# Fused attention, gated value and Fourier mixing on one core: engines write the first operands, four S on empty banks, gate products ahead of the last sums, first unfolds on GpSimd

### What is the reference?

```python
# hashed attention: B, H, S, D = 2, 8, 768, 64; 6 hash bits
mask = q_bucket[:, :, :, None] == k_bucket[:, :, None, :]      # buckets: signs of q @ proj, k @ proj
scores = np.where(mask, scale * q @ k.T, -1e9)
attn = exp(scores - max); attn /= attn.sum(-1) + 1e-9
x = attn @ v                                    # -> (2, 768, 512)
# gate and value: causal convolution along the sequence, 5 taps a channel
gate = sigmoid(sum_k conv_w[k] * x shifted by K-1-k)
x = (gate * (x @ w_val)) @ w_out
# Fourier mixing and feed-forward
mixed = real(fft(fft(x, axis=1), axis=2))
u = x + mixed
un = (u - mean) / sqrt(var + 1e-6)
out = u + maximum(un @ w_ch1, 0) @ w_ch2        # 512 -> 2048 -> 512
```

### Which lines change?

- The first head's four high rows of the operands are written by ScalarE, VectorE and GpSimd in place of four DMAs; the hash bits of the first head are taken in halves; the first loads on the DMA queue are put in another order, and the third and fourth q/k tiles are split two units later.
- The first hash products and the third and fourth S take bank pairs 4 and 6, which the turned probabilities use only later.
- The first four gate products are made before the last sums of attention, and the first two folds before the last convolution.
- The three unfolds of the first block move from VectorE to GpSimd, between the folds of the second batch; ScalarE copies them back before it splits the spectra, and the six chunks of the feed-forward's weights come after the spectra.

In the diff the bodies of `hi_gv`, `lo_gv` and `gate_value`, which only moved up, are left out.

```diff
 FIRST = -5
-HASH_1 = 3
+HASH_1 = 4
+FIRST_BANKS = {("first", 0): 4, ("first", 1): 6, ("s", 2): 4, ("s", 3): 6}
 RING = 2
...
-    uses = [("first", 0), ("first", 1)]
+    uses = []
     for i in range(FIRST, UNITS):
-        if 0 <= i + S_LEAD < UNITS:
+        if 0 <= i + S_LEAD < UNITS and ("s", i + S_LEAD) not in FIRST_BANKS:
             uses.append(("s", i + S_LEAD))
...
-            return 128 * (n // SETS + 1) - (32 if n % SETS == 0 else 0)
+            return 128 * (n // SETS + 1) - (96 if n % SETS == 0 else 0)
...
-            def stack_hi(n):
-                s, hi = n % SETS, bits(qk_hi[n % 2][:, :])
+            def stack(n):
+                s, hi, lo = n % SETS, bits(qk_hi[n % 2][:, :]), bits(qk_lo[n % RAWS][:, :])
                 sp.wait_ge(qk_hi_ready, n + 1)
...
                 sp.dma_start(bits(a2q[s][0:D, :]), hi[0:D, :]).then_inc(set_loaded[s], 16)
-            def stack(n):
-                s, lo = n % SETS, bits(qk_lo[n % RAWS][:, :])
-                stack_hi(n)
                 low_qk_wait(sp, n)
...
             load_qk(1)
-            stack_hi(0)
+            sp.dma_start(ident[:, :], ident_in).then_inc(ident_loaded, 16)
+            sp.wait_ge(first_lo, 1)
+            sp.dma_start(bits(a2k[0][0:D, :]), bits(qk_lo[0][D:P, :])).then_inc(set_loaded[0], 16)
+            stack(1)
             load_v(0)
-            sp.dma_start(ident[:, :], ident_in).then_inc(ident_loaded, 16)
+            stack_bits(1)
             load_qk(2)
             load_qk(3)
-            stack(1)
             load_v(1)
-            stack_bits(1)
             for m in range(2):
...
                     load_v(n + 1)
-                if i % (2 * T) == 11 and 0 < pair + 2 < NPAIR and i > 0 or i == 1:
-                    stack(2 if i == 1 else 2 * (pair + 2))
+                if i % (2 * T) == 11 and 0 < pair + 2 < NPAIR and i > 0 or i == 2:
+                    stack(2 if i == 2 else 2 * (pair + 2))
                 if i % (2 * T) == 4 and 0 < pair + 1 < NPAIR:
                     stack_bits(2 * (pair + 1))
-                if i % (2 * T) == 5 and 1 < pair + 1 < NPAIR or i == 2:
+                if i % (2 * T) == 5 and 1 < pair + 1 < NPAIR or i == 3:
                     stack(2 * (pair + 1) + 1)
...
                 if i == FIRST:
+                    pool.wait_ge(qk_hi_ready, 1)
+                    for dst, rows in ((a1k, slice(D, P)), (a2q, slice(0, D))):
+                        pool.tensor_tensor(dst[0][rows, :], bits(qk_hi[0][rows, :]), ones[rows, 0:1].to_broadcast([D, S]),
+                                           ALU.mult).then_inc(first_rows, 1)
+                    pool.wait_ge(first_rows, 4)
                     scale_qk(2)
...
                     scale_qk(2 * (pair + 2) + 1)
-                if i % (2 * T) == 9 and 1 < pair + 2 < NPAIR or i == 0:
-                    lo_qk(2 if i == 0 else 2 * (pair + 2))
-                if i % (2 * T) == 11 and 1 < pair + 2 < NPAIR or i == 1:
-                    lo_qk(3 if i == 1 else 2 * (pair + 2) + 1)
+                if i % (2 * T) == 9 and 1 < pair + 2 < NPAIR or i == 2:
+                    lo_qk(2 if i == 2 else 2 * (pair + 2))
+                if i % (2 * T) == 11 and 1 < pair + 2 < NPAIR or i == 3:
+                    lo_qk(3 if i == 3 else 2 * (pair + 2) + 1)
...
                 pool.tensor_tensor(w1_lo[:, at_], w1_raw[:, at_], bits(w1_hi[:, at_]), ALU.subtract).then_inc(w1_split, 1)
+            def unfold_first(t):
+                pool.wait_ge(u_step, 2 * (t + 1))
+                up, down, twice = y[:, t * C + CH:(t + 1) * C], y[:, t * C:t * C + CH], un[:, t * C:(t + 1) * C]
+                pool.tensor_tensor(twice[:, 1:CH + 1], up, down, ALU.add).then_inc(unfold_step, 1)
+                pool.tensor_tensor(twice[:, C - 1:CH:-1], up[:, 0:CH - 1], down[:, 0:CH - 1], ALU.subtract).then_inc(unfold_step, 1)
+                pool.tensor_tensor(twice[:, 0:1], up[:, CH - 1:CH], down[:, CH - 1:CH], ALU.subtract).then_inc(unfold_step, 1)
+                pool.wait_ge(unfold_step, 3 * (t + 1))
+                pool.sem_inc(unfolded, 1)
...
                     lo_fold(b, k)
+                    if b == 1 and k == 3:
+                        unfold_first(0)
+                        unfold_first(1)
+            unfold_first(2)
             for chunk in range(W1_FIRST):
...
                 act.wait_ge(hashed, n // 2)
+                if n == 2:
+                    act.wait_ge(first_rows, 4)
                 act.wait_ge(set_loaded[(n - 2) % SETS], set_count(n - 2))
...
-                lo = bits(qk_lo[0][:, :])
                 act.wait_ge(first_lo, 1)
-                act.dma_start(bits(a1q[0][D:P, :]), lo[0:D, :]).then_inc(set_loaded[0], 16)
-                act.dma_start(bits(a2k[0][0:D, :]), lo[D:P, :]).then_inc(set_loaded[0], 16)
+                act.dma_start(bits(a1q[0][D:P, :]), bits(qk_lo[0][0:D, :])).then_inc(set_loaded[0], 16)
...
-                act.wait_ge(first_ksign, 1)
-                act.activation(a2k[0][PEN:MX, :], bits(a2k[0][PEN:MX, :]), ACT.Copy, scale=BIG).then_inc(first_kbits, 1)
+                for half in range(2):
+                    cols = slice(half * HALF, (half + 1) * HALF)
+                    act.wait_ge(first_ksign, half + 1)
+                    act.activation(a2k[0][PEN:MX, cols], bits(a2k[0][PEN:MX, cols]), ACT.Copy, scale=BIG).then_inc(first_kbits, 1)
...
             hi_qk(0)
+            act.wait_ge(qk_hi_ready, 1)
+            act.copy(a1q[0][0:D, :], bits(qk_hi[0][0:D, :])).then_inc(first_rows, 1)
             hi_qk(1)
...
+            def hi_gv(b, i):
...
             for i in range(FIRST, UNITS + 4):
...
                     sigmoids(0)
+                    for m in range(CT - 1):
+                        hi_gv(0, m)
                 if i % 2 == 0 and 0 <= i - 4 < UNITS:
...
                     turned_hi(i // 2, 2)
-                if i % (2 * T) == 8 and 1 < pair + 2 < NPAIR or i == -1:
-                    hi_qk(2 if i == -1 else 2 * (pair + 2))
-                if i % (2 * T) == 10 and 1 < pair + 2 < NPAIR or i == 0:
-                    hi_qk(3 if i == 0 else 2 * (pair + 2) + 1)
+                if i % (2 * T) == 8 and 1 < pair + 2 < NPAIR or i == 1:
+                    hi_qk(2 if i == 1 else 2 * (pair + 2))
+                if i % (2 * T) == 10 and 1 < pair + 2 < NPAIR or i == 2:
+                    hi_qk(3 if i == 2 else 2 * (pair + 2) + 1)
                 if i % (2 * T) == 3 and 1 < pair + 1 < NPAIR or i == HASH_1 + 1:
...
                     hi_x(0, X_SLOTS.index(i))
-            def hi_gv(b, i):
...
                 act.wait_ge(unfolded, HT * r + t + 1)
+                if isinstance(r, int) and r == 0:
+                    act.wait_ge(stats_ready, 2 * (t + 1))
                 act.copy(y[:, bass.ds((HT * r + t) * C, C)], un[:, t * C:(t + 1) * C]).then_inc(u_ready, 1)
...
                 copy_y(0, k)
+            hi_fold(0, 0)
+            hi_fold(0, 1)
             for i in range(2 * CT):
                 hi_gv(1, i)
-                if i < T:
-                    hi_fold(0, i)
+                if 2 + i < T:
+                    hi_fold(0, 2 + i)
             copy_y(1, 0)
...
                 hi_w1(chunk)
+            for t in range(HT):
+                copy_u(0, t)
             hi_seq(1, 0)
-            hi_w1(3)
+            deviations(0)
             hi_seq(1, 1)
-            deviations(0)
             hi_zero(1)
-            hi_w1(4)
-            copy_u(0, 0)
             hi_seq(1, 2)
-            hi_w1(5)
-            copy_u(0, 1)
             hi_seq(1, 3)
-            copy_u(0, 2)
-            for chunk in range(6, 9):
+            for chunk in range(3, 9):
                 hi_w1(chunk)
...
         def _(dve):
-            dve.memset(psum[:, 0:2 * RING, HALF:HALF + 1], CLAMP).then_inc(clamp_ready, 1)
+            dve.memset(psum[:, :, HALF:HALF + 1], CLAMP).then_inc(clamp_ready, 1)
             dve.wait_ge(proj_loaded, 16)
...
-                q_rows, k_rows = slice(0, 32), slice(D, D + 32)
                 product = ring("first", 0)
                 dve.wait_ge(first_hashed, 1)
-                dve.tensor_scalar(halves(a2k[0][PEN:MX, :]), product[k_rows, :, :], 0.0, pencol[k_rows, 0:1],
-                                  ALU.is_gt, ALU.subtract).then_inc(first_ksign, 1)
-                dve.tensor_scalar(halves(a2q[0][PEN:MX, :]), product[q_rows, :, :], 0.0, pencol[q_rows, 0:1],
-                                  ALU.is_gt, ALU.subtract).then_inc(first_qbits, 1)
+                for dst, rows, done in ((a2k, slice(D, D + 32), first_ksign), (a2q, slice(0, 32), first_qbits)):
+                    for half in range(2):
+                        dve.tensor_scalar(dst[0][PEN:MX, half * HALF:(half + 1) * HALF], product[rows, half, :], 0.0, pencol[rows, 0:1],
+                                          ALU.is_gt, ALU.subtract).then_inc(done, 1)
...
             lo_qk(0)
+            dve.tensor_copy(a1k[0][0:D, :], bits(qk_hi[0][D:P, :])).then_inc(first_rows, 1)
             lo_qk(1)
             sign_bits(0)
```

(91 more changed lines are left out.)

### Where does the old version spend its time?

How to read it: one execution, slowest core, us unless ns; L and a number is a source line. 1 busy time by engine, 2 the same in 40 slices (tenths; PEclk the granted TensorE clock), 3 DMA queues, 4 the chain that set the end, 5 groups by cost and what they waited for, 6 DMA issues and landing times.

```text
span 668.4 us, 10389 instructions
## 1 busy us (share of the span) xinstructions
PE 631.5 (94%) x3684; PEld 579.7 (87%) x3684; DVE 385.6 (58%) x613; ACT 308.7 (46%) x611; POOL 240.8 (36%) x262
## 2 busy tenths in 40 slices
PE   3899989899999999899999699999999999999997
PEld 3789989898898989889888599999999999999996
DVE  4578898999898989696756678222221222221112
ACT  4588868687777788454333543321111111111110
POOL 1544565757575468187534365320000000000000
PEclk9799999999999999999999799999999999999999
DMA  8936564655655431111050530001000100010001
GB/s 213 233 98 163 116 163 115 162 135 143 147 152 144 102 90 34 26 45 46 1 189 2 189 127 1 0 1 48 0 0 0 47 0 0 0 48 1 0 1 47
DMA packets 38730, 50.57 MB, mean 76 GB/s; under 512 B 18528, under 2 KB 22880, under 8 KB 38688
## 3 DMA queue, kind: packets, MB, share of 16 engines
q1 hardware_dynamic: 38528, 49.64, 28.0%
q10 hardware_dynamic: 160, 0.39, 0.2%
HBM read 25.00 MB, written 3.19 MB: 42 GB/s over the span
## 4 chain that ended last, share of the span: by engine, by line
PE 71%; DVE 14%; issue 6%; POOL 3%; ACT 3%; DMA 2%; SPq 1%; POOLq 0%; DVEq 0%; ACTq 0%
PE psum L1306 58%; PE psum L1381 4%; DVE neg_max L1011 4%; DVE gate L1054 3%; PE psum L1406 3%; PE psum L1400 2%; PE psum L1399 2%; DVE sums L1029 2%; ACT probs L753 1%; POOL qk_lo L609 1%; POOL xT L629 1%; DVE pb_lo L1017 1%; DVE pa_lo L1017 1%; PE psum L1529 1%; DMA a2q<-qk_hi 1%
## 5 line engine op out<-in xcount | busy, mean ns | idle before, releaser
L1275 DVE SCALAR_TENSOR_TENSOR h_lo<-psum,h_hi 128x384 fp32r<-128x384 f32 x64 | 35.7, 558 | 171.1 <-ACT h_hi L955 171.1
L955 ACT ACTIVATE h_hi<-psum 128x384 fp32r<-128x384 f32 x64 | 31.5, 491 | 177.2 <-PE psum L1306 177.2
L753 ACT ACTIVATE probs<-psum,neg_max 128x768 f32<-128x768 f32 x96 | 87.0, 907 | 26.2 <-DVE neg_max L1011 24.7
L1011 DVE TENSOR_REDUCE neg_max<-psum 128x1 f32<-128x770 f32 x96 | 91.1, 949 | 13.8 <-PE psum L1306 12.9
L1306 PE MATMUL psum<-a1k,a1q 128*128 128x384 f32 x192 | 79.1, 412 | 9.4 <-ACT probs L753 7.3
L1306 PE MATMUL psum<-unt_hi,w_hi 128*128 (+1 forms) x256 | 87.0, 340 | 0.0
L1306 PE MATMUL psum<-unt_lo,w_hi 128*128 (+1 forms) x256 | 86.2, 337 | 0.0
L1306 PE MATMUL psum<-unt_hi,w_lo 128*128 (+1 forms) x256 | 85.9, 336 | 0.0
L1306 PE MATMUL psum<-w_lo,h_hi 128*128 128x512 f32 x192 | 75.9, 395 | 0.0
L1306 PE MATMUL psum<-w_hi,h_lo 128*128 128x512 f32 x192 | 75.8, 395 | 0.0
L1306 PE MATMUL psum<-w_hi,h_hi 128*128 128x512 f32 x192 | 74.6, 389 | 0.0
(11 more groups left out here) (144 smaller groups left out, 1402.0 us busy)
## 6 DMA issues: line engine op xcount, KB each, us to landing
w_raw<-in_w SPq DMA_DIRECT2D x8, 1024.0 KB, 7.9
qk_raw<-in_qk SPq DMA_DIRECT2D x16, 384.0 KB, 5.4
a1k<-qk_hi SPq DMA_DIRECT2D x32, 192.0 KB, 3.3
a1q<-qk_hi SPq DMA_DIRECT2D x16, 192.0 KB, 2.8
a2q<-qk_hi SPq DMA_DIRECT2D x16, 192.0 KB, 3.5
v<-in_v SPq DMA_DIRECT2D x16, 192.0 KB, 4.1
rec_b<-rec_dram SPq DMA_DIRECT2D x16, 192.0 KB, 3.9
out<-y SPq DMA_DIRECT2D x12, 256.0 KB, 2.1
```

The source lines that it names most:

```text
L753: act.activation(halves(probs[u % PBUF][:, :]), ring("s", u), ACT.Exp, bias=neg_max[:, col:col + 1], accum_out=den[:, col:col + 1]).then_i ...
L955: act.activation(h_hi[:, (j % 2) * HALF:(j % 2 + 1) * HALF], psum[:, j % 2, 0:HALF], ACT.Relu).then_inc(h_hi_ready, 1)
L1011: dve.tensor_reduce(neg_max[:, col:col + 1], psum[:, bank:bank + 2, 0:HALF + 1], AX.XY, ALU.max, negate=True).then_inc(max_done, 1)
L1275: dve.scalar_tensor_tensor(h_lo[:, half], psum[:, j % 2, 0:HALF], 0.0, bits(h_hi[:, half]), ALU.max, ALU.subtract).then_inc(h_lo_ready, 1)
```

### How fast was the old version?

| | |
|---|---|
| time, median of 3 runs | 670.6 us (669.3 to 675.94) |
| profiled execution: its time, its span | 670.21 us, 668.4 us |
| TensorE busy / VectorE / ScalarE / GpSimd | 94% / 58% / 46% / 36% of the span |
| mean granted TensorE clock of the profiled execution | 0.986 |

### What did the forecast say?

The prediction took most of the span as bound by TensorE, so only its idle and slow stretches could be won: 4.5 + 1.7 + 6.1 = 12.3 us, giving 658.3, raised to 659.5 us for new waits, range 655 to 665.

### Did it help?

Change in run time: -1.3%.

The change takes 662.45 us (median, 661.21 to 665.19) against 670.11 us before on the same footing: ratio 0.9874, interval 0.9835 to 0.9913.

The account below looks back on a forecast made before the run.

Parts of the forecast that it names:

- the largest term: At the second batch's low spectra: unfolds on GpSimd and copies ahead save 4.8 us, plus 1.3 us of clock: 6.1 us.
- The start: First head's operands and scores: engine-written rows and four S on empty banks bring scores and exponentials earlier, counted 4.5 us.
- the middle: End of attention to last convolution: earlier gate products remove a 1.7 us wait, earlier folds shorten a 1.2 us one; 1.7 net.
- 1.3 us for the clock: Just after the low-spectra gap the page's clock falls to 7 tenths; most of that, some 1.3 us, should go too.
- 2 us for the first scores: First scores, beginning at 12.88 us: with engines copying rows, sign bits and scaling come last, at about 11: 2 us.
- a lead at the fifth exponential: First head: with four S on empty banks, the fifth exponential could begin near 19 us instead of 24.25.
- The failed step: At the first gate product: putting gate products ahead of the last sums removes TensorE's wait of 1.7 us.
- The forecast's warning: Before the last convolution: folds taken earlier may push the low parts of x onto TensorE's path; no separate size given.
- allowance of 1.2 us for new waits: Whole kernel: some of the summed gain will be lost to new waits, so 659.5 us instead of 658.3.

### Why was the prediction right, and where its terms were not?

The forecast was 659.5 us within 655 to 665, and the kernel took 662.45 us. The time lies in the range and the largest term held, but the gain was 7.7 to 8.4 us where 11.1 were forecast, and one term had the wrong sign. The change has three parts: the start (engines write the first operands, four scores on empty banks), the middle (gate products ahead of the last sums, two folds ahead of the last convolution) and the end (the first unfolds on GpSimd).

The main cause of the gain is the end of the Fourier stage. The forecast counted 6.1 us there: VectorE's unfolds stood between the low halves of the spectra, TensorE waited 6.3 us for them, and its clock fell with the wait. With that part alone the kernel took 0.9914 of the time before (0.9879 to 0.9948), 5.8 us less; the waits fell to 1.1 us and the granted clock of the 10 us around them rose from 0.66 to 1.00. In the traces the stretch up to the feed-forward is 7.1 us shorter. GpSimd had idle time for the unfolds between the folds, as supposed. The forecast's 1.3 us for the clock was a guess that it did not work out from rows, and no run prices the clock apart from the waits.

The start was forecast at 4.5 us and alone gave 3.1 us (1.5 to 4.7), so its size is not refuted by the time. Its steps are, by the traces. The forecast counted 2 us for the first scores by summing operations at the lengths that they had before; but VectorE's first subtraction took 2.31 us instead of 1.02, because GpSimd copied rows at the same time, and the first scores came only 0.3 us earlier. With those rows written by DMA the subtraction took 1.01 us and the first scores came at 10.95 us instead of 12.6. The fifth exponential came 4.2 us earlier all the same, with TensorE's granted clock from 19.6 to 25 us at 1.00 instead of 0.50, which the forecast left out. And it took a lead at the fifth exponential for a lead of the kernel. At the ninth exponential the lead was over 9 us, and at the thirteenth 1 to 3 us: the third head's hash bits went to the DMA queue 3.4 us earlier, but behind the stacks of two heads, and landed no earlier (41.7 us against about 41).

The middle was forecast to gain 1.7 us, and alone it made the kernel 4.4 us slower (ratio 1.0066, 1.0041 to 1.0091). Within the change it costs as much: without it the kernel took 659.71 us against 664.24. The failed step is the one that took TensorE's wait of 1.7 us for the first gate product as the price of that order. Beside TensorE's path runs GpSimd's chain (last scaling of x, tables, low folds), and VectorE's fifth fold needs the buffer that the first low fold frees. In the kernel before that low fold ended at 318.8 us and the fifth fold began at 319.12. That chain took 35.2 to 35.7 us from its scaling to its first low fold in all eight kernels compared that kept its order. By that estimate hardly more than 0.3 us could be won there, and the middle lost more. Gate products ahead of the last sums let the scaling begin 1.1 to 2.2 us later, relative to the one before it. Folds taken earlier filled the four fold buffers, so VectorE stood idle 5.5 us for GpSimd with the gate products behind it in its queue; TensorE waited, and in the whole change its clock fell as well. That GpSimd paced the kernel after is shown by moving only its own work: with four of the 16 table chunks ahead of the last scaling the kernel took 658.58 us instead of 664.24. The forecast's warning, that the folds might push the low parts of x onto TensorE's path, came true at 0.9 us, the least of it.

That the time fell within the range was in part luck. The forecast's allowance of 1.2 us for new waits was far less than the error of the middle, 4.7 us by the medians and 6.1 by the ratio. The three parts measured alone sum to 4.5 us faster by their ratios and 7.7 us by their medians, which from 670.6 us is about 666 or about 663 us, on either side of the range's end. That difference and that to the whole lie within the noise of the three taken together; whether anything more stands behind it stays open.

### What carries over to other kernels?

An idle gap of the busiest engine prices a change only if nothing else comes to the next meeting point later: follow the queue of each engine from the gap to there, and look at what stands still (here GpSimd idled 13.9 us before its last scaling, its chain behind that took some 35.5 us whatever TensorE did, and it met the other path within 0.3 us). The second chain limits what a gap can give, and the first limits what the second can: earlier tables and loads moved the ratio from 0.9886 to 0.9777 with the middle, and only from 0.9824 to 0.9806 without it. In an in-order queue, what is put first delays what another engine waits for, and a small buffer ring turns work taken early into a block for all that is queued behind it. A lead at the start is worth what is left of it after the next late operand; compare the same instruction in both traces some heads later before counting it.

### What did the runs show of the hardware?

- VectorE's operations on SBUF grow long beside GpSimd's two-input ones. VectorE's subtraction for qk_lo (128x768, two inputs) took 2.31 us beside GpSimd's 1.46 us copy, and 1.01 us without it; its 64x768 cast 1.71 us against 0.56. Its 128x512 folds took 1.7 to 1.8 us beside GpSimd's low folds, and 0.69 us with GpSimd idle. The Trainium skill, on the page "SBUF — State Buffer", section "Who interferes with whom", says that the two share one pair of ports, held for a whole instruction; by that rule the loser waits for the other's end, and the trace agrees: the 1.3 us that VectorE lost is nearly GpSimd's whole operation of 1.46 us. VectorE's record begins 0.03 us before GpSimd's, too close to say which came first.
- The price of a fallen clock can be more than half of the wait ahead of it: behind the wait of 4.4 us for g_lo, with the two early folds put back, twelve output products took 5.3 us (325.32 to 330.60), where they had taken 2.85 us behind a wait of 1.2 us (327.82 to 330.67). The length of the last wait alone does not settle it: behind one of 2.0 us the granted clock was 0.62 over the next 3.8 us in the whole change, and 1.00 with the middle alone.
- A DMA of 96 KB landed in 2.2 us with little else in flight and in 5.4 us behind the stacks of two heads.
